# Score biases by DMA broadcast of ready-made differences, and one 128-row tile for the last query blocks of two heads

## What was changed

VectorE makes, once, for each query block the differences between the running sum at the block's first row and at each key; these go to DRAM, and for each block of each pair SyncE broadcasts them to all partitions, straight into `z`. (A number that is the same for a whole row drops out of the softmax.) GpSimd no longer makes biases but only masks the diagonals. The 64-row last blocks of the two heads now lie in one 128-row tile: the queries of head 0 in partitions 0 to 63, those of head 1 in 64 to 127, with zeros in the other head's columns, so one product of 128 rows gives the scores of both. The fifth score piece is gone, and the tables that place the pieces in slots are new. Values and queries of the last block are loaded into zeroed tiles, and the high and low parts of the values take one GpSimd instruction each.

```diff
-        cum_k = sb("att", 0, "cum_k", [P, 2, S])
-        z = sb("att", 0, "z", [P, 2, Z_COLS])
+        z = sb("att", 0, "z", [P, Z_WIDE])
...
+            for i in range(NBLK):
+                nc.vector.tensor_scalar(cum_rel[:, Z_AT[i]:Z_AT[i + 1]], cum[:, 0:AT[i + 1]], -1.0,
+                                        cum[:, AT[i]:AT[i] + 1], ALU.mult, ALU.add).then_inc(rel_made, 1)
...
-            def load_cum(pair):
-                for h in range(2):
-                    sp.dma_start(cum_k[:, h, :],
-                                 cum_dram[pair * 2 + h:pair * 2 + h + 1, :].to_broadcast([P, S])).then_inc(cum_in, 16)
+            def load_z(n, i):
+                pair = PASSES[n][0]
+                for bank, nth in Z_HELD[n, i].items():
+                    sp.wait_ge(t_filled[bank], nth)
+                if i < LAST_BLK:
+                    rows_of = cum_dram[pair * 2:pair * 2 + 2, Z_AT[i]:Z_AT[i + 1]]
+                    sp.dma_start(z_heads(n, i), rows_of.unsqueeze(0).to_broadcast([P, 2, AT[i + 1]]))\
+                        .then_inc(z_in[n % 2][i], 16)
+                    return
+                for h in range(2):
+                    row = cum_dram[pair * 2 + h:pair * 2 + h + 1, Z_AT[i]:Z_AT[i + 1]]
+                    sp.dma_start(z_view(n, i, 0)[LAST_ROWS[h]], row.to_broadcast([REST, S]))\
+                        .then_inc(z_in[n % 2][i], 16)
...
-            def load_pair(p):
+            def load_pass(n):
                 (queries, keys)
-                sp.wait_ge(bias_raw, p * NBLK)
-                load_cum(p)
-                sp.wait_ge(v_split, p)
-                load_v(p)
+                sp.wait_ge(v_split, POOL_NTH["vl", n - 1, 0])
+                load_v(n)
+                for i in BLOCKS_OF[PASSES[n][1]]:
+                    load_z(n, i)
...
+            load_pass(1)
             sp.dma_start(wr_raw[:], w_r.rearrange("(c p) n -> p c n", p=P)).then_inc(wr_in, 16)
             sp.dma_start(wk_raw[:], w_k.rearrange("(c p) n -> p c n", p=P)).then_inc(wk_in, 16)
...
-                for h in range(2):
-                    done = nc.gpsimd.tensor_scalar(z_view(h, i), cum_k[0:r, h, 0:n], -1.0,
-                                                   cum_qp[0:r, i, h:h + 1], ALU.mult, ALU.add)
-                diag = z[0:r, :, Z_AT[i] + AT[i]:Z_AT[i + 1]]
-                nc.gpsimd.affine_select(out=diag, in_=diag, compare_op=ALU.is_ge, fill=masked, base=0,
-                                        pattern=[[0, 2], [-1, r]], channel_multiplier=1).then_inc(bias_ready, 1)
+                pool.wait_ge(z_in[n % 2][i], Z_LOADS[n, i])
+                if i < LAST_BLK:
+                    diag = z_heads(n, i, AT[i])
+                    nc.gpsimd.affine_select(out=diag, in_=diag, compare_op=ALU.is_ge, fill=masked, base=0,
+                                            pattern=[[0, 2], [-1, P]], channel_multiplier=1).then_inc(bias_ready, 1)
+                    return
+                diag = z_view(n, i, 0, AT[i])
+                nc.gpsimd.tensor_tensor(diag, diag, later[:], ALU.add).then_inc(bias_ready, 1)
...
+                if piece == "s4":
+                    for t in range(2):
+                        for m, (a, b) in enumerate(((0, 0), (1, 0), (0, 1))):
+                            done = nc.tensor.matmul(s_bank[t][:, 0:HALF], q_part(n, a, LAST_BLK),
+                                                    k_part(n, b, t * HALF, (t + 1) * HALF), start=m == 0, stop=m == 2)
+                        done.then_inc(s_filled[t], 1)
+                    return
...
-                for n, (h, k) in enumerate((h, k) for h in heads for k in range(first, end)):
-                    keys = z_view(h, i)[:, AT[k]:AT[k + 1]]
-                    done = nc.tensor.transpose(t_bank[bank][0:SIZE[k], n * r:(n + 1) * r], keys, ident[0:r, 0:r])
+                for h in heads if i < LAST_BLK else (0,):
+                    for k in range(first, end):
+                        c0 = AT[k] if k < LAST_BLK else S - P
+                        done = nc.tensor.transpose(t_bank[bank][:, at:at + P], z_view(n, i, h, c0, c0 + P), ident[:])
```

More of the change, by code:

```diff
@@ L94 @@
[L94 to L101, removed]
+PE_AT = [("s4", None, 2, 4, 4), ("q", 0, 0, 0, 0), ("k", 0, 1, 0, 0), ("vA", 5, None, 6, 6), ("w3", None, 3, 6, 6),
+         ("w2", 4, None, 5, 5), ("s2", 2, None, 2, 2), ("s1", 0, None, 1, 1), ("w1", 3, None, 4, 4),
+         ("s3", None, 1, 3, 3), ("gate",), ("nA", 5, None, 6, 6), ("vB", None, 5, 8, 8), ("w4", None, 4, 7, 7),
+         ("nB", None, 5, 8, 8)]
@@ L104, in pieces @@
+TABLES = {"PE": PE_AT, "ACT": ACT_AT, "DVE": DVE_AT, "POOL": POOL_AT}
+assert all(PASS_AT[-1] + at[3] < TWO_LEFT for table in (ACT_AT, DVE_AT) for _, *at in table if at)
 def pieces(table, slot):
@@ L107, in pieces @@
             yield None, piece
[L108 to L114, removed]
+            continue
+        for n, (_, kind) in enumerate(PASSES):
+            if slot - PASS_AT[n] == at[2 if kind == "F" and n < EARLY else "AB.F".index(kind)]:
+                yield n, piece
+Q_USES = {"A": [("q0", 0)], "B": [("q1", 1)], "F": [("q0", 0), ("q1", 1)]}
@@ L120, with count @@
          "w3a": (3, (0,), 0, 4), "w3b": (3, (1,), 0, 4), "w4a": (4, (0, 1), 0, 4), "w4b": (4, (0, 1), 4, 5)}
-def count_t_uses():
-    nth, nth_split, seen, split = {}, {}, [0, 0], [0, 0]
+def count(engine, made):
+    nth, seen = {}, {}
     for slot in range(LAST_SLOT):
[L126 to L133, removed]
@@ L137 @@
[L137 to L141, removed]
+        for n, piece in pieces(TABLES[engine], slot):
+            if n is None:
+                continue
+            for sem, what in made(n, piece):
+                seen[sem] = seen.get(sem, 0) + 1
+                nth[sem, n, what] = seen[sem]
+    return nth, seen
+S_BLOCKS = {"s1": (0, 1), "s2": (2,), "s3": (3,), "s4": (4,)}
@@ new lines, with part_of, pe_makes, act_makes @@
+E_BLOCKS = {"e1": (0, 1), "e2": (2,), "e3": (3,), "e5": (4,)}
+LAST_ROWS = [slice(h * REST, (h + 1) * REST) for h in range(2)]
+def part_of(piece):
+    return "AB".index(piece[1])
+def pe_makes(n, piece):
+    yield from ((f"t{bank}", name) for name, bank in t_uses(n, piece))
+    yield from ((f"split{bank}", name) for name, bank in t_uses(n, piece) if name[0] != "n")
+    if piece in S_BLOCKS:
+        yield "s", piece
+    if piece in ("vA", "vB"):
+        yield "pv", part_of(piece)
+def act_makes(n, piece):
+    for i in E_BLOCKS.get(piece, ()):
+        for h in range(2 if i < LAST_BLK else 1):
+            yield "exp", (i, h)
+    if piece in ("oA", "oB"):
+        yield "o", part_of(piece)
@@ new lines, in dve_makes, with pool_makes @@
+def dve_makes(n, piece):
+    for i in S_BLOCKS.get(piece, ()):
+        yield "read", i
+    if piece in ("rA", "rB"):
+        yield "inv", part_of(piece)
+    if piece in ("oA", "oB"):
+        yield "added", part_of(piece)
+    yield from ((f"t{bank}", name) for name, bank in t_uses(n, {"mA": "nA", "mB": "nB"}.get(piece, piece)))
+def pool_makes(n, piece):
+    if piece[0] == "b":
+        yield "bias", int(piece[1])
+    if piece == "vh":
+        yield "vh", 0
+    if piece == "vl":
+        yield "vl", 0
+    if piece in ("xA", "xB"):
+        yield "spread", part_of(piece)
@@ new lines @@
+(PE_NTH, PE_TOTAL), (ACT_NTH, ACT_TOTAL), (DVE_NTH, DVE_TOTAL), (POOL_NTH, POOL_TOTAL) = (
+    count(engine, made) for engine, made in
+    (("PE", pe_makes), ("ACT", act_makes), ("DVE", dve_makes), ("POOL", pool_makes)))
+assert all(DVE_NTH[key] == at for key, at in PE_NTH.items() if key[0] in ("t0", "t1"))
+assert all(ACT_NTH["o", n, part] == DVE_NTH["added", n, part] == PE_NTH["pv", n, part] for n, part in
+           ((n, part) for n, (_, kind) in enumerate(PASSES) for part in CHUNKS[kind]))
@@ new lines, in t_nth, with split_nth, last_block, last_scores @@
+def t_nth(n, name):
+    return PE_NTH[f"t{T_BANK[name]}", n, name]
+def split_nth(n, name):
+    return PE_NTH[f"split{T_BANK[name]}", n, name]
+def last_block(n):
+    return BLOCKS_OF[PASSES[n][1]][-1]
+def last_scores(n):
+    return max(PE_NTH["s", m, piece] for m in range(n + 1) for piece in S_BLOCKS if ("s", m, piece) in PE_NTH)
+V_LOADS = [16 * sum(2 if kind == "A" else 3 for _, kind in PASSES[:n + 1]) for n in range(len(PASSES))]
+Q_LOADS = [16 * sum({"A": 2, "B": 4, "F": 4}[kind] for _, kind in PASSES[:n + 1]) for n in range(len(PASSES))]
@@ new lines @@
+Z_LOADS = {(n, i): 16 * sum(1 if i < LAST_BLK else 2 for m in range(n % 2, n + 1, 2) if i in BLOCKS_OF[PASSES[m][1]])
+           for n, (_, kind) in enumerate(PASSES) for i in BLOCKS_OF[kind]}
+SPREADS = [(n, name) for n, (_, kind) in enumerate(PASSES) for name in ("nA", "nB") if part_of(name) in CHUNKS[kind]]
+S_ORDER = sorted((nth, n, piece) for (sem, n, piece), nth in PE_NTH.items() if sem == "s")
+S_BEFORE = {(n, piece): max(DVE_NTH["read", m, i] for i in S_BLOCKS[old])
+            for (_, m, old), (_, n, piece) in zip(S_ORDER, S_ORDER[1:])}
@@ new lines @@
+FIRST_SCORES = {"A": "s1", "B": "s3", "F": "s1"}
```

(98 more changed lines are left out.)

497 lines of the change are left out of this document (271 added, 226 removed), and 3 rows, old and new, of the table DVE_AT.

## What the kernel has to compute

```python
def _attn_ref(q, k, v, s):                 # q, k, v: 4 x 8 heads x 576 x 64, s: 4 x 8 x 576
    scores = scale * np.matmul(q, k.transpose(0, 1, 3, 2))
    causal = np.triu(np.ones((S, S), dtype=bool), k=1)
    cum = np.cumsum(np.maximum(s, 0.0), axis=-1)
    bias = -(cum[:, :, :, None] - cum[:, :, None, :])
    scores = np.where(causal, -1000000000.0, scores + np.minimum(bias, 0.0))
    scores = scores - np.max(scores, axis=-1, keepdims=True)
    attn = np.exp(scores)
    attn = attn / (np.sum(attn, axis=-1, keepdims=True) + 1e-09)
    return np.matmul(attn, v)

def reference(**kwargs):
    x = attention, heads side by side      # 4 x 576 x 512
    x = _moe_ref(x, ...)   # r * v: gate of x @ w_r, value of relu(x @ w_k) ** 2 @ w_v, x mixed with its predecessor
    return _moe2_ref(x, ...)               # token mixing (576 -> 256 -> 576), channel mixing (512 -> 1536 -> 512)
```

## Where the time went without the edit

| what | value |
|---|---|
| median of 3 runs | 924.64 us |
| span of the profiled execution | 920.5 us |
| TensorE busy | 875.0 us, 95% |
| VectorE busy | 515.2 us, 56% |
| GpSimd busy | 396.7 us, 43% |
| ScalarE busy | 377.8 us, 41% |
| DMA moved | 51.74 MB, mean 56 GB/s |
| granted TensorE clock | full, but about 0.7 in the slices from 69 to 115 us |
| chain that ended last | TensorE 76%, issue 7%, GpSimd 7%, VectorE 5%, ScalarE 4% |

### Profiler output for the unedited kernel

How to read it: one execution, slowest core, us unless ns; L and a number is a source line. 1 busy time by engine, 2 the same in 40 slices (tenths; PEclk the granted TensorE clock), 3 DMA queues, 4 the chain that set the end, 5 groups by cost and what they waited for, 6 DMA issues and landing times.

```text
span 920.5 us, 16464 instructions
## 1 busy us (share of the span) xinstructions
PE 875.0 (95%) x5797; PEld 769.7 (84%) x5797; DVE 515.2 (56%) x1193; ACT 377.8 (41%) x950; POOL 396.7 (43%) x684
## 2 busy tenths in 40 slices
PE   5876889999999999999999999999999999999998
PEld 4665678888899988998899997888888888888898
DVE  3667577878878788788766754124322422242232
ACT  2575576557565675656634442121111112111111
POOL 4575888766967769677755615400000000000000
PEclk9997799999999999999999999999999999999999
DMA  4661212141131320413013114100110020010010
GB/s 103 196 182 39 64 42 52 28 104 40 45 100 27 86 58 20 98 46 87 1 46 154 46 53 163 51 1 1 46 52 1 23 75 1 1 47 1 1 46 24
DMA packets 79968, 51.74 MB, mean 56 GB/s; under 512 B 60240, under 2 KB 69072, under 8 KB 79888
## 3 DMA queue, kind: packets, MB, share of 16 engines
q1 hardware_dynamic: 79888, 50.70, 19.0%
HBM read 41.17 MB, written 9.51 MB: 55 GB/s over the span
## 4 chain that ended last, share of the span: by engine, by line
PE 76%; issue 7%; POOL 7%; DVE 5%; ACT 4%; DMA 1%; SPq 1%; DVEq 0%; POOLq 0%; ACTq 0%
PE psum L174 57%; PE psum L782 6%; PE psum L738 4%; PE psum L753 3%; POOL sq L661 2%; ACT z L970 2%; POOL v_hl L584 1%; PE psum L719 1%; DVE p_t L1174 1%; DVE z L1156 1%; POOL z L598 1%; PE psum L763 1%; POOL k_lo L665 1%; PE psum L849 1%; PE psum L836 1%
## 5 line engine op out<-in xcount | busy, mean ns | idle before, releaser
L1314 DVE SCALAR_TENSOR_TENSOR hid_lo<-psum,hid_hi 128x512 fp32r<-128x512 f32 (+1 forms) x60 | 38.3, 638 | 154.5 <-ACT hid_hi L1081 154.5
L1081 ACT ACTIVATE hid_hi<-psum 128x512 fp32r<-128x512 f32 (+1 forms) x60 | 33.3, 555 | 201.5 <-PE psum L174 201.5
L598 POOL TENSOR_SCALAR z<-cum_k,cum_qp 128x128 f32<-128x128 f32 (+4 forms) x160 | 92.5, 587 | 47.5 <-DMA cum_k<-cum_scratch 34.7
L970 ACT ACTIVATE z<-z,z_min 128x128 f32<-128x128 f32 (+4 forms) x160 | 95.0, 596 | 36.2 <-DVE z_min L1156 36.0
L174 PE MATMUL psum<-u_hi,c_hi 128*128 128x512 f32 (+1 forms) x240 | 90.3, 376 | 0.0
L174 PE MATMUL psum<-hid_hi,c_hi 128*128 128x512 f32 (+1 forms) x240 | 90.0, 375 | 0.0
L174 PE MATMUL psum<-hid_hi,c_lo 128*128 128x512 f32 (+1 forms) x240 | 88.6, 369 | 0.0
L174 PE MATMUL psum<-u_hi,c_lo 128*128 128x512 f32 (+1 forms) x240 | 88.6, 369 | 0.0
L174 PE MATMUL psum<-hid_lo,c_hi 128*128 128x512 f32 (+1 forms) x240 | 88.6, 369 | 0.0
L174 PE MATMUL psum<-u_lo,c_hi 128*128 128x512 f32 (+1 forms) x240 | 88.6, 369 | 0.0
L1156 DVE CUSTOM_DVE_ANT_0 z<-psum,z 128x128 f32<-128x128 f32 (+4 forms) x160 | 70.5, 478 | 24.8 <-PE psum L738 18.1
(11 more groups left out here) (131 smaller groups left out, 2171.9 us busy)
## 6 DMA issues: line engine op xcount, KB each, us to landing
cum_k<-cum_scratch SPq DMA_DIRECT2D x32, 288.0 KB, 3.6
q_raw<-in_q SPq DMA_DIRECT2D x32, 144.0 KB, 2.6
k_raw<-in_k SPq DMA_DIRECT2D x32, 144.0 KB, 3.0
mixed_scratch<-gate SPq DMA_DIRECT2D x32, 144.0 KB, 1.8
x_t<-mixed_scratch SPq DMA_DIRECT2D x8, 576.0 KB, 4.6
out<-o_sb SPq DMA_DIRECT2D x18, 256.0 KB, 2.0
v_raw<-in_v SPq DMA_DIRECT2D x32, 128.0 KB, 2.3
c_raw<-in_moe_w_ch SPq DMA_DIRECT2D x4, 768.0 KB, 6.5
```

What stands on the lines that cost most here:

```text
L598: done = nc.gpsimd.tensor_scalar(z_view(h, i), cum_k[0:r, h, 0:n], -1.0, cum_qp[0:r, i, h:h + 1], ALU.mult, ALU.add)
L970: nc.scalar.activation(w, w, ACT.Exp, bias=z_min[0:SIZE[i], h, i:i + 1], scale=-1.0, accum_out=z_sum[0:SIZE[i], p % 2, i, h:h + 1]).then_i ...
L1081: nc.scalar.activation(hid[f % 3][0][:, 0, 0:WIDTH[j]], s_bank[f % 2][:, 0:WIDTH[j]], ACT.Relu)\
L1314: nc.vector.scalar_tensor_tensor(lo, s_bank[f % 2][:, 0:WIDTH[j]], 0.0, hi.bitcast(F32), ALU.max, ALU.subtract).then_inc(hid_lo, 1)
```

## Expected

TensorE was taken to bound the kernel from about 145 us to the mixer, with no engine full before. Some 8 us saved there plus 0 to 5 us in the opening, nearer the low end, gave 915 us, between 905 and 927.

## On the chip

Slower: a run takes 4.5% more time than it did.

The changed kernel takes 965.61 us (963.52 to 970.2, 4 runs) against 925.0 us on the same chip: ratio 1.0446, interval 1.0409 to 1.0483. It is 40.6 us slower, where 915 us was forecast.

The account below looks back on a forecast made before the run.

Parts of the forecast that it names:

- TensorE saves about 0.7 us for each pair, some 8 us: From about 145 us to the mixer: cheaper last-block scores and transposes save TensorE 0.7 us for each of about 12 pairs.
- the last block's scores, put at 1.2 us falling to about 0.7 us: Per pair on TensorE: twelve products of 288 columns, about 1.2 us, become six over 128 rows, about 0.7 us.
- The transposes of the weights: Last block, per pair on TensorE: ten transposes of 64 rows become five of 128, saving 0.2 us.
- what was saved on the other engines: From about 145 us to the mixer: VectorE, ScalarE and most GpSimd bias savings lie beside TensorE's path and bring nothing.
- in the stage with the gated steps only TensorE's own work counts: From about 145 us to the mixer TensorE sets the pace, busy 98.79 of 100 us, so only its savings count.
- the opening gains 0 to 5 us: Before about 145 us: less GpSimd work, 5.8 us for each of four pairs, against added traffic; net gain nearer the low end.
- The prediction's strongest way to the other side: Opening: SyncE's in-order queue holds weights and next biases, DMA delays it, ending near 932 us; slower by over 0.5%: 0.15.
- The low clock that was to go with it: Opening: while it waits for DMA, TensorE's clock stays low for longer; part of the way to 932 us.
- traffic stands against the gain: Opening: a pair's broadcasts grow from 2 x 288 KB to about 1.6 MB, 4 MB more with DMA at 0.61.

## Review

### Why the prediction was wrong

The changed kernel took 965.61 us, 40.6 us more than before, where 915 us was forecast. The main cause is the new slot tables, which the printed part of the diff does not show: the lists that give every piece of a pair its place on each engine. On TensorE they press a later pair's pieces into 9 slots, where they had 13. With the tables of before put back alone, on the changed data path, the kernel took 930.0 us instead of 965.61 us, 35.6 us less, and the turns, the stretch with the gated steps, took 375.6 us instead of 405.7 us. The second cause is the order of the loads in SyncE's queue in the opening: with two loads moved ahead as well, the kernel took 906.74 us, another 23.3 us less, and 16.8 us less than the 923.53 us of the kernel before beside it.

**That TensorE saves about 0.7 us for each pair, some 8 us: right in the sum, not in its terms.** With the tables put back, the turns took 375.6 us against 384.1 us before, 8.5 us less, and TensorE's busy time for 8 pairs fell from 233.83 to 227.54 us, 0.8 us a pair. But the last block's scores, put at 1.2 us falling to about 0.7 us, fell from 1.21 to 0.96 us a pair (9.7 and 7.7 us for eight). No measured row stood behind the 0.7 us. The transposes of the weights gave about 0.3 us a pair where 0.2 us was forecast, and the rest came from products that the sum left out; that the total fits is in part luck. The turns became shorter by no more than TensorE's busy time in them, 9.0 us, so what was saved on the other engines brought nothing there, as forecast.

**That in the stage with the gated steps only TensorE's own work counts: the step that failed.** That was read from a TensorE that was busy 98.79 of 100 us, and it was true of the schedule that kept it so. The diff replaced that schedule, and the prediction gave it no price. In the new one a later pair's queries and keys are transposed in the same slot through the same two banks, where each had a slot of its own, and ScalarE and VectorE must have split the queries before the keys can follow: 8.4 us of stops in four turns. Another 3.6 us went to the second value products, which waited for the last split of the weights. No stop was much over 1.0 us, but together TensorE stood 18.2 us without work in these four turns (252.20 less 233.99), where it had stood 3.5 us. TensorE's saving of 0.8 us a pair was lost with it: its busy time for those turns was 233.99 us, as long as before. In the first turn it stood 4.6 us for GpSimd, where it had stood 1.3 us; with the old tables that was 1.3 us again. Moving single pieces did not help: with the keys moved behind the gated products the waits went to the first scores and the kernel took 971.24 us; with the queries one slot earlier they went to the bank that the pair before holds, and it took 962.67 us, 2.9 us less, which is within the noise.

**That the opening gains 0 to 5 us: wrong in sign, by the mechanism that the prediction itself named against it.** The opening grew by 20.1 us. The receptance weights, held in SyncE's queue behind biases that wait for the pair before, were worth 14.5 us (951.15 us with their load ahead). The mixing coefficients, held behind the first pair's biases, were not foreseen, and were worth 3.7 us, near the noise (961.93 us). The prediction's strongest way to the other side, this queue, was priced at 932 us; it left out the tables, and the kernel that has late loads and the old tables did take 930.0 us. The low clock that was to go with it hardly did: the mean granted clock in the opening was 0.91 before and after. With both loads early and the tables of before, the opening ends at 120.1 us, 8.2 us earlier than before the change. How much of that is work that GpSimd no longer does, and how much the clock, whose mean there was 0.96, was not run apart.

**That traffic stands against the gain: not in the way feared.** The kernel with all the broadcasts (67 MB through the queues instead of 51) is the fastest of all, at 906.74 us. With the broadcasts issued twice from the fifth pair on, the changed kernel took 994.45 us, the largest landing 12.6 us after its issue instead of 4.8 us. There is room for this traffic once, in these turns, not twice.

What stays open: which of the tables' entries matter, since the slots and the order within a slot were put back together, on all four engines and with one entry of the mixes. That it is the number of slots, and not the order within them, is read from the waits and was not run alone. The sum of the causes is not simple either: the loads bring back 18.2 us one by one with the new tables and 23.3 us together with the old ones, since the new tables hold the opening too once the loads are early (it then ended at 133.4 us with them, the keys moved, and at 120.1 us with the old ones). The kernel before took 923.5 to 925.7 us beside these runs, so a difference between two of them is good to about 2 us.

### What to carry to other kernels

A busy share near 100% belongs to a schedule, and a diff that rewrites the tables of that schedule has to be priced by them: list, for each engine-to-engine handover, how many slots lie between maker and user before and after, and look for a stop where a handover loses its slot. When loads become conditional on earlier work (a refill that waits for the old content), look at everything that stands behind them in the same issuing queue, and put what nobody blocks ahead. To judge a change that has several parts, put the schedule back on the new data path: here that separated a gain of 17 us, with the loads mended too, from a loss of some 57 us.

### What the runs showed of the hardware that was not expected

**Stops cost more than their idle time.** The same 1786 products in four turns were busy 233.99 us with 18.2 us of stops and 227.54 us with 4.1 us: on top of 14.2 us of idle time, 6.5 us went in busy time. The products themselves hardly ran longer. Their lengths, added up from the trace, are 533.5 and 531.6 us, which is more than the busy time because they overlap; a product behind a stop overlaps with none before it. Counted with the shortest, there were 44 stops and 13, which makes some 0.2 us for each stop beyond its idle time.

**Two 64-row products side by side are nearly as cheap as one of 128 rows.** TensorE's groups of the last block's scores in the four turns, and one run of six such products, before the change and with the tables put back:

```profile
L738 PE MATMUL psum<-k_t,q_t 64*64 64x288 f32 x96 | 9.7, 307 | 0.0
...
245.09 0.61 PE L738 MATMUL psum<-k_t,q_t 64*64 64x288 f32 x6
```

```profile
L977 PE MATMUL psum<-qk_t 128*128 128x288 f32 x48 | 7.7, 294 | 0.0
...
235.84 0.96 PE L977 MATMUL psum<-qk_t 128*128 128x288 f32 x6
```

Six small ones, which last 0.31 us each, are done in 0.61 us, six full ones, which last 0.29 us, in 0.96 us. A pair had two runs of six small ones and now has one run of six full ones, so that one shared tile for two heads saves 0.25 us a pair on these products and not half of them. The Trainium skill, "TensorEngine Tiling (Array Packing)", section "Tiling Modes", says that different tiles of the array work independently and can execute products in parallel. The trace agrees: three full products would take about 0.56 us by the spacing of the six (an estimate: 0.29 us and twice 0.13 us), and six small ones take 0.61 us.
